# Attention with two expert layers: first batch's sums in the output banks, norms in the next round, early choice later

## The edit

The sums of a round's first batch go into the two banks that the output of the next round's first chunk will use, and are formed in one piece right after the last chunk's product. The fourth pair of the second batch's sums is formed one chunk later. The norms of a round move from its end to behind the next round's first output. Their square root is Newton's method on twice the root, with three operations an iteration in place of four. In rounds 1 and 2 output 7 moves ahead of the second key subtraction, and `choose_lead` moves from behind `place` to behind output 6 of round 2.

```diff
+TWICE = 1 << 23
...
     for _ in range(3):
         st.did(dve.reciprocal(t, y))
         st.then(dve.tensor_scalar(half_y, y, 0.5, None, ALU.mult))
-        if y.shape[-1] == 1:
-            st.then(dve.scalar_tensor_tensor(y, t, half_s, half_y, ALU.mult, ALU.add))
-        else:
-            st.then(dve.tensor_tensor(t, t, half_s, ALU.mult))
-            st.then(dve.tensor_tensor(y, t, half_y, ALU.add))
+        st.then(dve.scalar_tensor_tensor(y, t, half_s, half_y, ALU.mult, ALU.add))
+
+def newton_sqrt_twice(dve, st, y, s, t, twice_s):
+
+    st.did(dve.tensor_scalar(twice_s, s, 2.0, None, ALU.mult))
+    st.then(dve.tensor_scalar(t.bitcast(U32), s.bitcast(U32), 1, None, ALU.logical_shift_right))
+    st.then(dve.tensor_scalar(y.bitcast(U32), t.bitcast(U32), SQRT_SEED + TWICE, None, ALU.add))
+    for _ in range(3):
+        st.then(dve.reciprocal(t, y))
+        st.then(dve.tensor_tensor(t, t, twice_s, ALU.mult))
+        st.then(dve.scalar_tensor_tensor(y, y, 0.5, t, ALU.mult, ALU.add))
...
-        kv_ps = ps[:, 6:8, :].rearrange("p a n -> p (a n)")[:, 0:PAIRS * KV_STEP].rearrange("p (r n) -> p r n", n=KV_STEP)
+
+        def kv_ps(b):
+            first = 6 if b % 2 else 2 * (b // 2 % 2)
+            return ps[:, first:first + 2, :].rearrange("p a n -> p (a n)")[:, 0:PAIRS * KV_STEP].rearrange(
+                "p (r n) -> p r n", n=KV_STEP)
...
                 if pairs[0] == 0:
-                    pe.wait_ge(s["ksub"], 1 if b == 0 else b + 2 - b % 2)
                     pe.wait_ge(s["ek"], b + 1)
+                    if b % 2 == 0 and b > 0:
+                        pe.wait_ge(s["xev"], G * (b // 2) - 1)
...
                     if j == 1 and not first:
                         kv(2 * n + 1, (0, 1, 2))
+                    if j == 2 and not first:
                         kv(2 * n + 1, (3,))
+                    if j == G - 1 and not last:
+                        kv(nxt, (0, 1, 2, 3))
...
                 if not last:
-                    kv(nxt, (0, 1, 2))
-                if not last:
                     x_T(n, G - 1)
                     logits(n, G - 2)
                     logits(n, G - 1)
-                    kv(nxt, (3,))
...
-                newton_sqrt(dve, st, nrm[:, :], ssq[:, n % 2, :], nt[:, :], half[:, 0, :], half[:, 1, :])
-                st.then(dve.tensor_scalar(nrm[:, :], nrm[:, :], EPS_NORM, None, ALU.add))
+                newton_sqrt_twice(dve, st, nrm[:, :], ssq[:, n % 2, :], nt[:, :], twice[:, :])
+                st.then(dve.tensor_scalar(nrm[:, :], nrm[:, :], 0.5, EPS_NORM, ALU.mult, ALU.add))
...
             k_fold(4)
-            norms(0)
             for n in range(1, SUP):
                 last = n == SUP - 1
                 nxt = 2 * n + 2
                 kv_normal(2 * n)
                 x_out(n, 0)
+                norms(n - 1)
                 choose(n - 1)
...
                 place(n - 1)
-                if n == 2:
-                    choose_lead(dve, st, 0)
...
                 x_out(n, 6)
+                if n == 2:
+                    choose_lead(dve, st, 0)
+                x_out(n, 7)
                 if not last:
                     k_subtract(nxt + 1)
                 else:
                     first_low(1)
-                x_out(n, 7)
                 x_out(n, 8)
                 if not last:
                     q_max(n + 1, 1)
-                    norms(n)
```

More of the change, by code:

```diff
@@ L226, in program @@
         nt = sb("nt", [P, G], F32, tmp)
-        half = sb("half", [P, 2, G], F32, tmp)
+        twice = sb("twice", [P, G], F32, tmp)
         lg = sb("lg", [P, G, 2, E], F32, tmp)
@@ L549, in kv @@
                     for n, (slot, g) in enumerate(KV_CHUNKS[b % 2]):
-                        i = nc.tensor.matmul(kv_ps[:, r, 0:2 * (DH + 1)],
+                        i = nc.tensor.matmul(kv_ps(b)[:, r, 0:2 * (DH + 1)],
                                              ek[:, slot, 2 * r:2 * r + 2, :].rearrange("p h d -> p (h d)"),
@@ L757, in kv_normal @@
                     dve.wait_ge(s["mm"], G * (b // 2 - 1) + (5 if x == 0 else G))
-                st.then(dve.tensor_scalar(ksum[:, :], kv_ps[:, :, DH], EPS, None, ALU.add))
+                sums = kv_ps(b)
+                st.then(dve.tensor_scalar(ksum[:, :], sums[:, :, DH], EPS, None, ALU.add))
                 st.then(dve.reciprocal(ksum[:, :], ksum[:, :]))
@@ L761, in kv_normal @@
                     pr, cols = slice(t * DH, (t + 1) * DH), slice(t * (DH + 1), t * (DH + 1) + DH)
-                    i = dve.tensor_tensor(kvn[pr, x, :, cols], kv_ps[pr, :, cols],
+                    i = dve.tensor_tensor(kvn[pr, x, :, cols], sums[pr, :, cols],
                                           ksum[pr, :].unsqueeze(2).to_broadcast([DH, PAIRS, DH]), ALU.mult)
```

## The computation

```python
def _attn_ref(q, k, v):
    q_s = np.exp(q - np.max(q, axis=-1, keepdims=True))
    q_s = q_s / (np.sum(q_s, axis=-1, keepdims=True) + 1e-09)
    k_s = np.exp(k - np.max(k, axis=2, keepdims=True))
    k_s = k_s / (np.sum(k_s, axis=2, keepdims=True) + 1e-09)
    kv = np.einsum('bhsd,bhse->bhde', k_s, v)
    return np.einsum('bhsd,bhde->bhse', q_s, kv)

x = attn_out.transpose(0, 2, 1, 3).reshape(4608, 512)
# layer 1: rows with x @ w_skip > 0 go to expert argmax(x @ w_gate), one of 8:
#   x + gate * (relu(x @ w1[e]) @ w2[e]); the other rows stay as they are
# layer 2: logits = (x / (norm(x) + 1e-6)) @ (emb / (norm(emb) + 1e-6)).T / tau
#   gate * (relu(x @ w1[e]) @ w2[e]) with e = argmax(logits), one of 8
```

## Baseline

| | before |
|---|---|
| time, median of 3 | 1120.43 us (1120.02 to 1123.1) |
| profiled execution, its time | 1118.11 us |
| its span | 1116.4 us |
| TensorE matmul busy | 1044.0 us (94%) |
| TensorE weight load busy | 895.7 us (80%) |
| VectorE busy | 608.5 us (55%) |
| ScalarE busy | 425.2 us (38%) |
| GpSimd busy | 191.8 us (17%) |
| TensorE busy from 80 to 120 us | 33.52 us of 40.00 |
| VectorE busy from 80 to 120 us | 33.30 us of 40.00 |
| mean granted TensorE clock | 0.974 |

### Profiler output for the unedited kernel

The page is one execution under the profiler, slowest core; times in us unless marked ns, Lnnn a source line. Parts: engine busy times, 40 slices in busy tenths (PEclk is TensorE's granted clock), DMA queues, the critical chain, the costliest instruction groups (busy, mean ns, idle before and its releaser), DMA issues.

```text
span 1116.4 us, 24915 instructions
## 1 busy us (share of the span) xinstructions
PE 1044.0 (94%) x5786; PEld 895.7 (80%) x5787; DVE 608.5 (55%) x1721; ACT 425.2 (38%) x734; POOL 191.8 (17%) x292
## 2 busy tenths in 40 slices
PE   3779889998999999979999988999999999999997
PEld 3779889876888888868888877888888888888885
DVE  6697887674756658576676553632234223425522
ACT  1444445524435445355363314422233223333521
POOL 3233352430100101111101010110002100101111
PEclk9989989899999999989999999999999999999999
DMA  9887790651521614426334113742116211625440
GB/s 232 207 191 198 211 309 33 216 175 58 194 82 58 220 59 143 135 87 233 134 122 139 58 44 121 256 146 75 66 47 217 80 66 47 231 80 202 134 156 25
DMA packets 109941, 153.12 MB, mean 137 GB/s; under 512 B 53127, under 2 KB 69511, under 8 KB 109904
## 3 DMA queue, kind: packets, MB, share of 16 engines
q1 hardware_dynamic: 86304, 72.01, 22.7%
q0 software_dynamic: 22384, 80.62, 20.7%
q10 hardware_dynamic: 1216, 0.04, 0.1%
HBM read 122.59 MB, written 31.10 MB: 138 GB/s over the span
## 4 chain that ended last, share of the span: by engine, by line
PE 79%; DVE 8%; issue 5%; SPq 2%; POOL 2%; DMA 2%; ACT 1%; DVEq 0%; ACTq 0%; POOLq 0%
PE ps L1334 32%; PE ps L1352 32%; PE ps L1364 5%; PE ps L1327 2%; PE ps L1381 2%; PE ps L582 2%; DMA kb<-in_k 1%; SPq L333 1%; PE ps L550 1%; PE ps L605 1%; PE ps L1373 1%; POOL qs L380 1%; POOL rows L416 1%; DVE qmax L745 1%; PE ps L592 1%
## 5 line engine op out<-in xcount | busy, mean ns | idle before, releaser
L1352 PE MATMUL ps<-wts,hs 128*128 (+1 forms) x1608 | 404.0, 400 | 6.0 <-DVE outb L1496 4.6
L1334 PE MATMUL ps<-wts,xs 128*128 (+1 forms) x1608 | 382.6, 394 | 12.6 <-DVE wts L1469 7.0
L1334 PEld LDWEIGHTS ps<-wts,xs 128*128 128x128 f32 x1608 | 305.8, 190 | 78.0 <-issue 13.6
L1352 PEld LDWEIGHTS ps<-wts,hs 128*128 128x128 f32 x1608 | 293.4, 189 | 66.2 <-issue 7.5
L1282 ACT ACTIVATE hr<-ps 128x512 f32<-128x512 f32 x134 | 79.6, 597 | 229.8 <-PE ps L1334 226.6
L1474 DVE TENSOR_TENSOR xs<-ps,xs 128x512 fp32r<-128x512 f32 x68 | 47.0, 692 | 218.8 <-ACT xs L1239 218.8
L1246 ACT CAST hs<-ps 128x512 fp32r<-128x512 f32 x134 | 78.3, 586 | 207.3 <-PE ps L1352 138.4
L1480 DVE TENSOR_TENSOR hs<-ps,hs 128x512 fp32r<-128x512 f32 x134 | 91.9, 687 | 104.2 <-ACT hs L1246 98.1
L1469 DVE TENSOR_TENSOR wts<-stage,wts 128x2048 f32 x48 | 107.5, 2283 | 0.0
L291 POOL DMA_DIRECT2D stage<-in_w x52 | 39.3, 757 | 388.4 <-DVE wts L1469 367.4
L1232 ACT CAST wts<-stage 128x2048 f32 x48 | 89.1, 1908 | 0.3
(11 more groups left out here) (221 smaller groups left out, 1005.4 us busy)
## 6 DMA issues: line engine op xcount, KB each, us to landing
stage<-in_w POOLq DMA_DIRECT2D x52, 1024.0 KB, 7.3
xa<-rows SPq DMA_DIRECT2D x68, 256.0 KB
xring<-rows SPq DMA_DIRECT2D x67, 258.0 KB
vaug<-in_v SPq DMA_DIRECT2D x72, 128.0 KB, 3.2
kb<-in_k SPq DMA_DIRECT2D x8, 1024.0 KB, 6.3
qb<-in_q SPq DMA_DIRECT2D x8, 1024.0 KB, 8.3
stage<-in_w SPq DMA_DIRECT2D x4, 1024.0 KB, 12.8
rows<-padrow SPq DMA_DIRECT2D x15, 258.0 KB, 3.1
```

Of the source, the lines that this page charges most:

```text
L1334: i = nc.tensor.matmul(ps[:, 1 + half, :], xs[:, a, c, :], wts[:, bass.ds(x & 1, 1), w, c * F + half * 512:c * F + half * 512 + 512].rearr ...
L1352: i = nc.tensor.matmul(ps[:, 5, :], hs[:, a, c, :], wts[:, bass.ds(x & 1, 1), w, KC * F + c * D:KC * F + (c + 1) * D].rearrange("p o n -> ...
```

## On the chip

Change in run time: -0.67%.

The kernel after took 1115.22 us, median of 8 runs (1106.45 to 1116.88), against 1121.71 us for the kernel before (8 runs, 1119.03 to 1125.2). The ratio is 0.9933 with a 95% interval of 0.9912 to 0.9954, so about 7.5 us faster by the ratio (the medians differ by 6.5 us). The profiled execution, 1106.45 us with a span of 1104.7 us, was the quickest of the eight; its gain of 11.7 us is more than the change brings as a rule. The same kernel was therefore profiled once more: 1111.97 us, span 1110.2 us.

The account below looks back on a forecast made before the run. In the attention stage TensorE was taken as the limit, with VectorE close behind. The terms 8 + 2 + 1 + 1 - 4 = 8 us gave 1112 us, range 1106 to 1118.

Parts of the forecast that it names:

- Waits of the output product for the normalised sums: Where one round gives way to the next in attention, about 8 of TensorE's 9.6 us of waits should go.
- Length of the norms: On VectorE behind the round's first output, with GpSimd quiet, 15 operations should take about 3 us, against 6.4 us for 18.
- Overlap through early sums: Sums formed before a round's last transposes and logits, so their normalising overlaps with TensorE's work; part of the 8 us.
- Output 7 (of a round's eighth chunk) ahead of the key subtraction: Output 7 before the key subtraction should take about 2 of the 3.6 us for which transposes wait for outputs.
- Later early choice: Frees the wait for key maxima, 3.2 us at its longest, but stands ahead of that round's output 7; credited 1 us.
- Cost inside the rounds: Norms and split second sums push back the key maximum of rounds 1 and 2; charged 2 us per round, 4 us.
- Clock: Behind the 4.4 us wait eight products took 2.10 against 1.16 us; fewer waits should return about 1 us.

## Afterwards

### Why the prediction was right, and where its terms were off

The prediction was 1112 us, a gain of 8 us with a chance of 0.82 for faster; the measured gain is 7.5 us (ratio 0.9933, interval 0.9912 to 0.9954). The main cause of the gain is the place of the norms, the root and reciprocals of the rows' sums of squares, on VectorE. At the end of a round they stood ahead of the normalising of the next key-value sums, for which TensorE had nothing else to do. Moved alone in the kernel before, they made it 4.6 us faster (ratio 0.9959, interval 0.9938 to 0.998); put back alone in the kernel after, they made it 16.7 us slower (1129.65 against 1112.91 us), slower than the kernel before. The gain came out within 1 us of the forecast in part by luck: several terms were off, and they made up for each other.

- Waits of the output product for the normalised sums. The prediction took 8 of 9.6 us away; 8.6 went. This step was right: the waits of 4.39, 1.91 and 2.34 us at the ends of rounds are gone. The norms' move alone took 5.7 of them, and 3.0 us came back as waits of the second batch's sums for the choice of experts behind the norms.
- Length of the norms. About 3 us for 15 operations was forecast, 3.1 us was measured, against 5.4 to 6.4 us while GpSimd was busy. The place did this and not the root: the old 18 operations took 3.2 us at the new place. With the four-operation root put back alone the kernel took 1113.58 us, ratio 0.993.
- Overlap through early sums. The prediction counted on forming the sums before the last transposes. With the sums alone put back where they were, the norms left in the round, the ratio was 0.9922: no loss. With the early sums and the norms at the end it was 1.0077. So the early sums were no part of the gain that the runs can show. That they need the moved norms to do no harm is argued from a trace: formed first, they push the last squares back, and the norms waited 1.82 us for them.
- Output 7 (of a round's eighth chunk) ahead of the key subtraction. 2 of the 3.6 us for which transposes wait for outputs were forecast, 2.4 us went in the trace. The new order alone is not shown to be the reason: with it kept and only the early sums put back, these waits were 4.6 us.
- Later early choice (the pick of the expert whose weights are loaded first). 1 us was credited. The wait for key maxima, 3.24 us at its longest, went, and one of 3.0 us for output 7 came, 5.4 us in a second trace. With the choice put back alone the ratio was 0.9945 against 0.9931, intervals overlapping, so the credit was not shown.
- Cost inside the rounds. 4 us were charged to later key maxima. The size was about right and the place wrong: the maxima's waits did not grow (3.7 us before, 1.3 and 3.0 us in the two traces after), but the ranks wait 3.0 us, where they had not waited, and the transposes of q 1.9 us, where it had been 0.4.
- Clock. This is the term that was most mis-sized: 1 us was credited for fewer waits. The mean granted clock of the attention stage rose from 0.92 to 0.96 in one trace of the kernel after and 0.94 in a second one, and TensorE's busy time for the same 1342 instructions fell by 7.3 and 3.0 us, as much as the idle time or more (5.0 and 2.8 us). The sum came out near because the idle time fell by less than forecast: the forecast's waits add to 8 + 2 + 1 - 4 = 7 us, and only 2.8 to 5.0 us of idle time went. How much the clock gives back differs between executions. Both traces had a high mean clock over the whole kernel, 0.982 and 0.980; five of the first eight executions had 0.971 to 0.974, no more than the usual 0.974 of the kernel before, and still took only 1115.21 to 1116.88 us. Over all 14 executions of the kernel after the mean was 0.976, over 31 beside the experiments of the kernel before 0.973. Span times one less the clock is 26.1 against 30.1 us, so an estimate of the clock's part is 4 us of the gain.

After a stop the clock is seen to be low. Over the 10 us behind the 3.24 us wait in round 2 of the kernel before the granted clock was 0.50, the lower of its two levels, 1.2 of 2.4 GHz; behind them it was 1.00. The columns are the window, its length, busy time (and instructions) of TensorE, its weight loads, VectorE, ScalarE and GpSimd, then the granted clock, the DMA share and GB/s:

```profile
147.00:157.00 10.00, 9.84 (x46) 9.52 (x47) 7.48 (x13) 4.95 (x8) 6.84 (x7) 0.50 1.05 306
157.00:178.00 21.00, 17.46 (x156) 17.03 (x154) 19.27 (x39) 10.49 (x19) 9.23 (x9) 1.00 0.53 203
```

The Trainium skill, "TensorE: Matmul & The Clock Gate", section "What's actually happening", says that the clock is gated by how busy the engine has been and that activity releases it. The rows agree that the clock is low behind a stop. They also show that busy time did not release it at once: TensorE was busy for 9.84 of the 10 us at the lower level.

What stays open: 3 to 4 us lie between the norms' move alone (0.9959) and the kernels with everything but the early sums (0.9922) or but the new root (0.993). The intervals overlap, and the parts left, output 7 and the second batch's sums in two pieces above all, were not run alone.

### What to carry to other kernels

Before an engine's work is placed at the end of a stage, ask which of its neighbours the next stage's first instruction waits for, and put that one first; work that is wanted only later can stand behind it even if the total stays the same. Look also for what waits at the new place: with the norms moved alone, 3.0 of the 5.7 us of waits removed came back as a wait for the choice of experts. Do not start a product earlier without looking at what it pushes back: here the early sums delayed the squares for which the norms waited, and the kernel that had them without the moved norms was 9 us slower than the kernel before. When a stop of TensorE is removed, look for the gain in idle time and also in busy time: in the traces here busy time fell by 7.3 and 3.0 us beside 5.0 and 2.8 us of idle time, and the busy time varied more between the two traces than the idle time did.

### What was not expected of the hardware

A tiny VectorE operation beside GpSimd can wait for more than one GpSimd instruction. The first operation of the early choice, on 1 x 8 numbers from two tensors in SBUF, took 0.15 us in the kernel before, with GpSimd quiet, and 0.62 us in one trace of the kernel after. It took 4.41 us in the other, 4.40 us with the old root and 2.28 us with the norms put back, and in these three it ended within 0.05 us of the last of GpSimd's five subtractions. The Trainium skill, "SBUF — State Buffer", section "Who interferes with whom", says that a VectorE instruction with two SBUF inputs contends with a GpSimd instruction that reads SBUF, and calls the port pair that the two share an exclusive lock. The traces agree in kind; the 4.41 us span the rest of five GpSimd instructions of about 1.0 us each, so the wait there lasted beyond one instruction.

The same kernel's executions differ by up to 10 us (1106.45 to 1116.88), and its two traces differ by 5.5 us of span, 2.4 of them in TensorE's one wait behind this operation, the rest mostly in how long the granted clock stayed low.
